# Second batch's local attention by pairs of units, and its value sums and first scores moved ahead

## The edit

The second batch's units go in six groups of two. A group's scores fill one tile of `ps_s` (480 of 512 columns), one VectorE instruction takes the maxima of both units, one the sums, one the reciprocals; `ps_o` and `ps_x` become one tile, so that the high and low parts of both units are one instruction each. Exponentials, transposes and products with the values stay by unit. The scores of four groups (eight units, before it three) and the transposes of the first group stand among the token products, with both of the batch's mean transposes ahead of them. VectorE now makes three in four of the copies to `PTA` (before it every second). The values for the block sums are loaded in eight halves into the buffer `raw` during the steps of the mixture of experts, and summed there. `m_project` 0 to 2 stand behind all units.

```diff
-              ((2, 0, -1), (2, 1, -1), (3, 0, 1), (3, 1, 2), (2, 2, 4), (3, 2, 6)))
+              ((2, 0, -1), (2, 1, -1), (3, 0, -1), (3, 1, 1), (2, 2, 3), (3, 2, 5)))
...
-SCORES_BEFORE = (2, 3, 5)
-MEANS_BEFORE = 4
+
+SCORES_BEFORE = {2: (0, 1), 4: (2,), 5: (3,)}
+TURNED_BEFORE = {5: 0}
...
+GROUPS = [[(u,) for u in range(NU)]] + [[(u, u + 1) for u in range(0, NU, 2)]] * (B - 1)
+GROUPS_UNTIL = [sum(len(g) for g in GROUPS[:b]) for b in range(B + 1)]
...
+SUM_AHEAD = {6: 0, 8: 1, 12: 3}
+SUM_BEHIND = {9: 2, 16: 6}
+SUMS_WAITING = {15: (4, 5)}
+LAST_SUM = 7
...
         ps_t = ctx.enter_context(nc.psum_tensor("ps_t", [P, 2, 512], F32))
-        ps_o = ctx.enter_context(nc.psum_tensor("ps_o", [P, 512], F32))
-        ps_x = ctx.enter_context(nc.psum_tensor("ps_x", [P, 512], F32))
+        ps_ox = ctx.enter_context(nc.psum_tensor("ps_ox", [P, 2, 512], F32))
...
+        def score_banks(b, g):
+
+            return ps_s[(GROUPS_UNTIL[b] + g) % 2]
+
+        def turned_by_scalar(b, u):
+
+            return u % 2 == 0 if b == 0 else u % 4 == 0
...
-                sp.wait_ge(a_s, b * NU)
+                sp.wait_ge(a_s, GROUPS_UNTIL[b])
...
                     load_queries(b, q)
+                sp.wait_ge(c_lo, N_TOK2)
+                for h in range(2 * PAIRS):
+                    load_half_of_values(b, h)
                 sp.wait_ge(m_av, b * NVG)
                 for q in range(2):
-                    for r in range(2 * q, 2 * q + 2):
-                        load_values(b, r)
                     for i in range(3):
                         load_windows(b, q, i)
+                for i in (1, 2):
+                    place_means(b, 0, i)
                 for t in range(TQ):
                     if t == TQ - 2:
-                        for i in (1, 2):
...
+            def a_scores(b, g):
+
+                units, banks = GROUPS[b][g], score_banks(b, g)
+                if g >= 2:
+                    pe.wait_ge(a_exp, GROUPS_UNTIL[b] + g - 1)
+                for u in units:
+                    score_waits(b, u)
...
+                    first, end = (0 if 2 * (u % TQ) + half == 0 else (2 if 2 * (u % TQ) + half == NW - 1 else 1)
+                                  for u in (units[0], units[-1]))
                     for r in range(2):
                         rows = slice(r * D, (r + 1) * D)
-                        mm(ps_s[u % 2][half * HALF:(half + 1) * HALF, r, 0:2 * KC], ident_b[rows, rows],
-                           mask_m[rows, which, :].unsqueeze(1).broadcast_to([HALF, 2, KC]), True, False)
...
+                        if first == end:
+                            masks = mask_m[rows, first, :].unsqueeze(1).broadcast_to([HALF, 2 * len(units), KC])
+                        else:
+                            masks = mask_m[rows, first:end + 1, :].unsqueeze(2).broadcast_to([HALF, 2, 2, KC])
...
+                pe.wait_ge(a_xl, grouped(b, TQ + t))
                 toks = slice(t * P, (t + 1) * P)
...
+            def attention_by_groups(b):
+
+                n = len(GROUPS[b])
+                for k in range(N_EARLIER, n + N_EARLIER):
+                    for u in GROUPS[b][k - N_EARLIER]:
+                        a_values(b, u)
+                    if k > n:
+                        m_value(b, k - n - 1)
+                    if k - 3 < n:
+                        for u in GROUPS[b][k - 3]:
+                            a_transpose(b, u)
+                    if k < n:
+                        a_scores(b, k)
+                for g in range(3):
+                    m_project(b, g)
...
+                    a_first_means(b + 1)
+                    a_second_means(b + 1)
                 for m in range(KT):
                     for t in range(2):
                         m_token2(b, t, m)
-                for t in range(2, TQ + 1):
-                    if more and t in SCORES_BEFORE:
-                        a_scores(b + 1, SCORES_BEFORE.index(t))
-                    if more and t == MEANS_BEFORE:
-                        a_first_means(b + 1)
-                    if t < TQ:
-                        for m in range(KT):
-                            m_token2(b, t, m)
+                for t in range(2, TQ):
+                    if more and t in TURNED_BEFORE:
+                        for u in GROUPS[b + 1][TURNED_BEFORE[t]]:
+                            a_transpose(b + 1, u)
+                    for g in SCORES_BEFORE.get(t, ()) if more else ():
+                        a_scores(b + 1, g)
+                    for m in range(KT):
+                        m_token2(b, t, m)
 
             for k in range(3):
...
             def a_exps(b, u):
-                act.wait_ge(a_max, b * NU + (u + 1))
+                g = GROUP_AT[b][u]
+                i = GROUPS[b][g].index(u)
+                if i == 0:
+                    act.wait_ge(a_max, grouped(b, u))
                 if u >= NPA:
                     act.wait_ge(a_t, b * NU + (u - NPA + 1))
                 for j in range(4):
-                    last = act.activation(PA[:, u % NPA, j, :], ps_s[u % 2][:, j % 2, (j // 2) * KC:(j // 2 + 1) * KC],
...
-                act.wait_ge(a_av, b * NU + (u + 1))
+            def a_x_hi(b, g):
+                units = GROUPS[b][g]
+                t, q, n = units[0] % TQ, units[0] // TQ, len(units)
+                act.wait_ge(a_av, b * NU + (units[-1] + 1))
+                act.activation(XT_h[:, 2 * q:2 * q + 2, t * P:(t + n) * P].rearrange("p k (u s) -> p k u s", u=n),
+                               x_of(units).rearrange("p u (k s) -> p k u s", k=2), ACT.Copy).then_inc(a_xh, 1)
...
+            def attention_by_groups(b):
+                n = len(GROUPS[b])
+                for k in range(N_EARLIER, n + N_EARLIER):
+                    if k <= n:
+                        a_exps(b, GROUPS[b][k - 1][0])
+                    a_x_hi(b, k - N_EARLIER)
+                    if k <= n:
+                        a_exps(b, GROUPS[b][k - 1][1])
+                    if k > n:
+                        m_value(b, k - n - 1)
+                    if k - 3 < n:
+                        for u in GROUPS[b][k - 3]:
+                            if turned_by_scalar(b, u):
+                                a_to_sbuf(b, u)
+                for g in range(3):
+                    m_project_hi(b, g)
...
-                    if more and t + 1 in SCORES_BEFORE[:2]:
-                        a_exps(b + 1, SCORES_BEFORE.index(t + 1))
-                    if more and t + 1 == MEANS_BEFORE:
-                        a_first_means(b + 1)
+                if more:
+                    a_first_means(b + 1)
+                    a_second_means(b + 1)
+                    for g in range(N_EARLIER - 1):
+                        for u in GROUPS[b + 1][g]:
+                            a_exps(b + 1, u)
+                    for g in TURNED_BEFORE.values():
+                        for u in GROUPS[b + 1][g]:
+                            if turned_by_scalar(b + 1, u):
+                                a_to_sbuf(b + 1, u)
 
             for r in range(2):
...
+            def a_maxima(b, g):
+
+                units = GROUPS[b][g]
+                slot, n = units[0] % NPA * 4, len(units) * 4
+                dve.wait_ge(a_s, GROUPS_UNTIL[b] + g + 1)
+                dve.tensor_reduce(nmaxA[:, slot:slot + n].rearrange("p (x r) -> p r x", r=2),
+                                  score_banks(b, g)[:, :, 0:n // 2 * KC].rearrange("p r (x c) -> p r x c", c=KC),
+                                  AX.X, ALU.max, negate=True).then_inc(a_max, 1)
+
+            def a_sums(b, g):
+
+                units = GROUPS[b][g]
+                slots = slice(units[0] % NPA, units[-1] % NPA + 1)
+                dve.wait_ge(a_exp, GROUPS_UNTIL[b] + g + 1)
+                dve.tensor_reduce(denA[:, 0, slots, :], sumA[:, slots, :, :], AX.X, ALU.add).then_inc(a_den, 1)
+                dve.wait_ge(a_den, 2 * (GROUPS_UNTIL[b] + g) + 1)
+                if b * NU + units[-1] >= NPA:
+                    dve.wait_ge(a_norm, b * NU + units[-1] - NPA + 1)
+                dve.reciprocal(denA[:, 1, slots, :], denA[:, 0, slots, :]).then_inc(a_den, 1)
 
...
+            def a_x_lo(b, g):
+                units = GROUPS[b][g]
+                t, q, n = units[0] % TQ, units[0] // TQ, len(units)
+                dve.wait_ge(a_xh, GROUPS_UNTIL[b] + g + 1)
+                dst = slice(t * P, (t + n) * P)
+                dve.tensor_tensor(XT_l[:, 2 * q:2 * q + 2, dst].rearrange("p k (u s) -> p k u s", u=n),
+                                  x_of(units).rearrange("p u (k s) -> p k u s", k=2),
+                                  XT_h[:, 2 * q:2 * q + 2, dst].bitcast(F32).rearrange("p k (u s) -> p k u s", u=n),
+                                  ALU.subtract).then_inc(a_xl, 1)
...
+            def attention_by_groups(b):
+                n = len(GROUPS[b])
+                for k in range(N_EARLIER, n + N_EARLIER):
+                    if k - 2 < n:
+                        a_sums(b, k - 2)
```

(182 more changed lines are left out.)

25 lines of the change are left out of this document (9 added, 16 removed).

## What the kernel has to compute

```python
k_sum = k.reshape(B, H, nb, block, D).max(axis=3)      # block = 32, nb = 24
v_sum = v.reshape(B, H, nb, block, D).mean(axis=3)
scores_l = scale * np.matmul(q, k.transpose(0, 1, 3, 2))
mask_l = np.abs(pos[:, None] - pos[None, :]) < window  # window = 16
scores_s = scale * np.einsum('bhsd,bhnd->bhsn', q, k_sum) + np.log(block)
scores_all = np.concatenate([np.where(mask_l, scores_l, -1e9), scores_s], axis=-1)
a = softmax(scores_all)
out = np.matmul(a, np.concatenate([v, v_sum], axis=2))
# then, per batch: x = moe(out); u = x + (relu(x^T tok1) tok2)^T; y = u + relu(u ch1) ch2
```

## The kernel as it stood

| what | us |
| --- | --- |
| median of 3 runs (434.46 to 435.12) | 434.73 |
| the profiled execution's own time | 435.47 |
| its span | 433.6 |
| TensorE busy | 422.9 (98%) |
| VectorE busy | 289.4 (67%) |
| ScalarE busy | 226.7 (52%) |
| GpSimd busy | 144.7 (33%) |
| TensorE's share of the chain that ended last | 88% |
| ScalarE's share of that chain | 4% |

### Profiler output for the unedited kernel

One profiled execution on the slowest core, in us unless ns is written; L12 is line 12 of the kernel. 1 busy time (PEld: TensorE's weight loads), 2 busy tenths in 40 slices (PEclk: granted clock), 3 DMA queues, 4 the chain that ended last, 5 costly groups with the idle time before them and its releaser, 6 DMA issues.

```text
span 433.6 us, 8330 instructions
## 1 busy us (share of the span) xinstructions
PE 422.9 (98%) x3218; PEld 362.3 (84%) x3218; DVE 289.4 (67%) x518; ACT 226.7 (52%) x581; POOL 144.7 (33%) x162
## 2 busy tenths in 40 slices
PE   8879999999999999999999999999999999999997
PEld 3659997887777899888877988898998899889985
DVE  5973569885497536877867875867665865565353
ACT  7986567864269746877846452444443323324120
POOL 5988936100237320002293575223112022200000
PEclk9999999999999999999999999999999999999999
DMA  8974380000790500000231013113212152301103
GB/s 275 343 245 138 88 313 2 2 1 2 258 344 6 168 2 1 2 2 0 70 114 62 2 48 98 48 50 97 57 43 95 72 200 68 99 0 50 48 2 145
DMA packets 14799, 39.66 MB, mean 91 GB/s; under 512 B 1656, under 2 KB 3368, under 8 KB 14760
## 3 DMA queue, kind: packets, MB, share of 16 engines
q1 hardware_dynamic: 14328, 38.60, 26.7%
q10 hardware_dynamic: 432, 0.52, 0.3%
HBM read 33.56 MB, written 4.72 MB: 88 GB/s over the span
## 4 chain that ended last, share of the span: by engine, by line
PE 88%; DMA 4%; ACT 4%; SPq 2%; issue 1%; DVE 0%; DVEq 0%; ACTq 0%
PE ps_s L781 30%; PE ps_o L781 19%; PE ps_x L781 16%; PE ps_t L781 11%; PE ps_t L969 4%; DMA VW<-in_vw 4%; ACT PA L1220 3%; PE ps_s L955 3%; PE ps_s L956 2%; PE ps_t L853 1%; PE ps_x L986 1%; ACT PTA L1254 1%; PE ps_s L1060 0%; PE ps_x L1060 0%; PE ps_o L1060 0%
## 5 line engine op out<-in xcount | busy, mean ns | idle before, releaser
L1472 ACT ACTIVATE HID_h<-HID_raw 128x384 fp32r<-128x384 f32 x48 | 25.1, 525 | 72.3 <-DVE HID_raw L1830 32.1
L724 POOL TENSOR_TENSOR W_raw<-W_raw 128x256 f32<-128x256 f32 x11 | 11.6, 1058 | 98.3 <-DMA W_raw<-in_ch 88.3
L781 PE MATMUL ps_s<-C_h,HID_l 128*128 128x512 f32 x96 | 37.8, 393 | 0.0
L781 PE MATMUL ps_s<-C_l,HID_h 128*128 128x512 f32 x96 | 37.7, 393 | 0.0
L781 PE MATMUL ps_s<-C_h,HID_h 128*128 128x512 f32 x96 | 37.7, 392 | 0.0
L1220 ACT ACTIVATE PA<-ps_s,nmaxA 128x120 f32<-128x120 f32 x96 | 34.1, 404 | 6.2 <-DVE nmaxA L1493 5.9
L1819 DVE SCALAR_TENSOR_TENSOR HID_l<-HID_raw,HID_h 128x384 fp32r<-128x384 f32 x48 | 27.9, 587 | 10.6 <-ACT HID_h L1472 8.3
L781 PE MATMUL ps_o<-V_h,W_h 128*128 128x384 f32 x96 | 32.8, 342 | 0.1
L1292 ACT ACTIVATE PM<-ps_s,nmaxM 128x128 f32<-128x128 f32 (+5 forms) x48 | 30.1, 633 | 4.9 <-DVE nmaxM L1586 4.5
L781 PE MATMUL ps_o<-V_h,W_l 128*128 128x384 f32 x96 | 32.4, 337 | 0.0
L781 PE MATMUL ps_o<-V_l,W_h 128*128 128x384 f32 x96 | 32.3, 337 | 0.0
(11 more groups left out here) (255 smaller groups left out, 1238.3 us busy)
## 6 DMA issues: line engine op xcount, KB each, us to landing
VW<-in_vw SPq DMA_DIRECT2D x12, 512.0 KB, 7.7
W_raw<-in_ch SPq DMA_DIRECT2D x12, 512.0 KB, 3.5
C_raw<-in_ch SPq DMA_DIRECT2D x12, 512.0 KB, 3.8
VT<-in_vT SPq DMA_DIRECT2D x8, 384.0 KB, 7.5
out_x<-US SPq DMA_DIRECT2D x11, 256.0 KB, 3.6
QT<-in_qT SPq DMA_DIRECT2D x7, 384.0 KB, 6.2
KP<-in_kT SPq DMA_DIRECT2D x6, 384.0 KB, 6.8
raw<-in_tok SPq DMA_DIRECT2D x4, 384.0 KB, 3.1
```

Source lines behind the costliest of these rows:

```text
L781: return pe.matmul(out, lhsT, rhs, start=start, stop=stop)
L1472: act.activation(*own(s, n, half), ACT.Relu).then_inc(g_hi, 1)
```

## A guess before measuring

It took ScalarE to set the pace in the second batch's attention before, and rings of waiting engines after: 6.5 + 2.4 - 1.5 = 7.4 us slower, nearly all on the path, so 442.0 us, range 435.5 to 446.5.

## On the chip

The edit cost 2.5% of the run time.

The changed kernel takes 445.49 us (median of 5 runs, 444.64 to 446.72) against 434.73 us (434.46 to 436.3): the ratio is 1.0249, 95% interval 1.0231 to 1.0267, or 10.8 us slower.

A forecast was written before the change was run, and what follows sets the result against it.

The forecast's parts named there:

- Little to win by pairing, 1.5 us: Second batch's attention: ScalarE sets the pace, TensorE has little idle time to win; pairing saves 1.5 us at most.
- The ring of 5.4 us a pair, 6 to 7 us idle in three rounds: Per group, values, transpose, exponentials, high part, low part, copy, next values: 5.4 us plus signals; TensorE idles about 2 us each.
- exponentials of unit 6 wait for unit 2's transpose: With four slots of PA, unit 6's exponentials wait for a transpose that TensorE issues behind group 0's values; no separate size.
- The second ring of 4.7 to 5.4 us: VectorE and ScalarE, per pair: maxima, exponentials, high part, low part, one or two copies; 4.7 to 5.4 us.
- The tail of 2.4 us: Last groups, no projection between them: first value product waits 1.4 us for high and low part; copies add about 1.
- The sum, 7.4 us: Net loss over the stretch: 6.5 + 2.4 - 1.5 = 7.4 us, nearly all on the path.
- The other side, 433.2 us: Counter-case: eight units scored early keep ScalarE ahead, rings never close, only the 1.5 us gain stays; faster given 0.13.

## Review

### Why the prediction was right, and where its sum fell short

**Main cause.** In the second batch's attention TensorE waits. From the first batch's token products to the fifth projection it was idle 0.7 of 50.9 us before, and is idle 10.4 of 61.8 us in the changed kernel; the clock that fell behind these gaps adds an estimated 3.4 us. The engines wait for each other in a ring: values of one pair of units, transpose, exponential, high part, low part, copy, values of the next pair; then the last groups run without the projections that stood between them before. Three small edits of order and buffers, none of which touches the work that is done, take 8 of the 10.8 us back: with ScalarE's high part and VectorE's copies moved forward, eight slots for the exponentials instead of four, and transposes ahead of the value product in the last groups, the kernel took 437.1 us against 445.5, and only 2.8 us more than the kernel before in the same comparison. With the units single and in their old order, but the value sums and means moved as in the change, the kernel took 434.1 us. So it is the order and the pairing, and not the moved sums, loads and means, that cost. Pairing and order were not parted further: no run had pairs in the old interleaving with projections between them, and none went back to the old split of the copies alone.

The rounds and the tail of these kernels, from their traces (us; start of the token products' first matmul, start of the values of the first and the fourth pair, start of the fifth projection). Each trace is one execution, and its own time stands beside the median, since the two differ by up to 2.1 us:

| kernel | median | the traced execution | products to first pair | first to fourth pair | fourth pair to fifth projection |
| --- | --- | --- | --- | --- | --- |
| changed | 445.5 | 445.5 | 16.1 | 17.6 | 27.7 |
| high part and copies earlier | 440.8 | 442.2 | 15.5 | 14.3 | 27.6 |
| eight slots | 440.4 | 440.7 | 15.5 | 12.6 | 28.1 |
| both | 439.5 | 438.8 | 15.5 | 12.8 | 26.9 |
| transposes ahead in the tail | 441.9 | 439.8 | 15.5 | 16.8 | 24.3 |
| all three | 437.1 | 435.8 | 15.5 | 12.8 | 23.5 |

Point by point:

- *Little to win by pairing, 1.5 us.* Right in kind. ScalarE took 1.96 us a unit and TensorE had 1.95 us of work; with the units single and the value sums moved away, TensorE set the pace at 1.88 us a unit. Scores of two units take 1.20 us as a pair and 0.64 each alone, 0.5 us over six pairs. The values of a pair took 1.17 us once and 1.33 or 1.35 us three times at full clock, against 0.66 for each unit alone, so there is little in them. From the busy time of the whole stretch the saving comes to about 2.2 us (see the point on the sum).
- *The ring of 5.4 us a pair, 6 to 7 us idle in three rounds.* Right. From values to values the rounds took 5.2, 5.9 and 6.5 us, the last of them partly at the lower clock, and TensorE was idle 7.0 us in them. The step "exponentials of unit 6 wait for unit 2's transpose" is in the trace: ScalarE waited 3.0 us there and 9.0 us for transposes in all, none of it with eight slots (440.4 us). The single terms were near: high part of a pair 0.61 and low part 0.69 against 0.7 reckoned, maxima of a pair 1.15 against 1.2. The forecast took about 2 us idle a round, where its own terms (5.4 less 3.9 us of work) give 1.5 and signals; it was 1.9 us in the first.
- *The second ring of 4.7 to 5.4 us.* A little too long. With the slot wait gone it set the pace, with 4.5 us from maxima to maxima and 12.6 / 3 = 4.2 us from the values of one pair to those of the next.
- *The tail of 2.4 us.* Nearly right as a wait: 1.5 us for high and low part, and 0.7 and 0.8 us for copies, 3.0 us. Swapping two steps there took the kernel to 441.9 us.
- *The clock.* This term was missing from the sum. From 143 to 146 us the granted clock was 0.50, that is 1.2 of 2.4 GHz, after TensorE had been busy 5.66 of 9.9 us, and again from about 150 to 156 us. The same work took longer: values of a pair 2.03 and 1.83 us against 1.33, the first value product 2.94 us against 1.65, four transposes 1.06 against 0.60 and 0.87 against 0.45. That adds up to 3.4 us, an estimate: no run changed the clock alone. The sum priced an idle gap at its length, but a gap also made the work behind it dearer. The Trainium skill, TensorE: Matmul & The Clock Gate, Part 1, says that a gate passes either half or all of a 2.4 GHz clock by how busy the engine has been recently. The trace agrees on both levels (0.50 and 1.00), and the busy share fell before the clock did.
- *The sum, 7.4 us.* TensorE's idle time in the stretch grew by 9.6 us, against 6.5 + 2.4 = 8.9 reckoned. Its busy time grew by 1.2 us; with 3.4 us of it from the clock, 2.2 us of work were saved, against 1.5 reckoned. These two errors cancel, and 9.6 - 2.2 + 3.4 = 10.8 us is the loss. By this balance, the 3.5 us between the forecast of 442.0 and the measured 445.5 are the clock's.
- *The other side, 433.2 us.* The head start of eight scored units did not keep the rings open: the exponentials of the fifth unit already waited 0.8 us for a slot.

What is left is the 2.8 us between the kernel with all three edits (437.1 us) and the kernel before (434.3 us in the same comparison). The trace of the former (an execution of 435.8 us) has TensorE wait 2.1 us with the values for the low part of the pair before, 1.8 us for a copy, and 0.8 us ahead of the first pair for nothing that the profile shows. That the pair of PSUM banks as one unit is the cause of the first was read from the trace and not tried.

### What to carry to other kernels

When instructions are merged to spare an engine, follow one item around all engines in their written order and add the ring up, buffer slots included; if the ring is longer than the bottleneck engine's work for the item, merging loses even though every engine has less to do. Keep other products of the bottleneck engine between the last items of a pipeline (the kernel with single units, which has them there, shows 0.2 us of waits on TensorE in all), and price a gap in TensorE's work with the slower clock that may follow it.

### What was not expected of the hardware

TensorE's clock fell to half while it was still busy more than half of the time (5.66 of 9.9 us), at 143 us, after single gaps of 1.9 and 2.4 us; by the estimate above the lower clock cost about a third of what the gaps did. With all three edits the granted clock of the stretch is 1.00, though TensorE is idle for 5.4 of its 55 us.

Two traces differ in little but the tail. With order and slots alone TensorE was busy 8.9 of 12.8 us, then idle for the whole 1.49 us between the values of the fourth pair and the first value product, and the granted clock of the next 3.9 us was 0.56. With transposes put into that gap as well, it was busy the same 8.9 of 12.8 us and then 1.00 of 1.49 us, and the clock stayed at 1.00; the value product of 12 matmuls took 1.69 instead of 2.67 us. These are single executions, so this points to what a little work in a gap can be worth and does not prove it.

Filling the gaps with idle matmuls, to price the clock by itself, was not tried; the kernel sets no PSUM tile aside for them (the two of `ps_s`, `ps_t` and `ps_ox` all serve its own products). The Trainium skill, PSUM — Partial Sum Buffer, section "PSUM bank collisions raise a hardware error", says that two engines may not access one bank in the same partitions at once; no run here shows it.

The changed kernel and its variants also scatter: 444.6 to 446.7 us, and 439.8 to 443.1 us with the tail edit alone, against 434.1 to 434.6 us of the kernel before on the same chip as the latter. On the other chip, though, the kernel before itself ranged from 434.5 to 437.7 us, so this is no mark of the pairs alone. What differs from run to run was not followed up.
